# A fused attention-read, routed-expert and dense network kernel: supertiles filled by expert order, the first one prepared inside the last slots, one table word per slot

**Trace summary.** One profiled execution on the slowest core, in us unless ns is written; L12 is line 12 of the kernel. 1 busy time (PEld: TensorE's weight loads), 2 busy tenths in 40 slices (PEclk: granted clock), 3 DMA queues, 4 the chain that ended last, 5 costly groups with the idle time before them and its releaser, 6 DMA issues.

```text
span 1481.6 us, 20361 instructions
## 1 busy us (share of the span) xinstructions
PE 1379.0 (93%) x6421; PEld 1122.7 (76%) x6422; DVE 575.8 (39%) x1005; ACT 313.7 (21%) x643; POOL 346.3 (23%) x270
## 2 busy tenths in 40 slices
PE   7888479999999999983999999999999999999997
PEld 5556358888888888872788888878788888888886
DVE  6777511222222222224444444444434444444343
ACT  4555211222222222222112111111211111111111
POOL 2445244103587361464401010010100101000000
PEclk9999679999999999995999999999999999999999
DMA  6887278612355342443101000010100101001000
GB/s 218 258 260 247 67 234 272 224 42 99 113 182 172 99 142 71 143 149 113 43 0 57 0 27 30 0 57 0 57 0 0 57 0 57 0 0 43 1 29 15
DMA packets 72929, 132.52 MB, mean 89 GB/s; under 512 B 9384, under 2 KB 29864, under 8 KB 72904
## 3 DMA queue, kind: packets, MB, share of 16 engines
q1 hardware_dynamic: 53080, 83.16, 16.7%
q0 software_dynamic: 8304, 28.06, 6.3%
q10 hardware_dynamic: 11520, 20.98, 4.4%
HBM read 93.31 MB, written 38.80 MB: 89 GB/s over the span
## 4 chain that ended last, share of the span: by engine, by line
PE 84%; DVE 8%; DMA 3%; issue 2%; ACT 1%; SPq 1%; POOL 0%; DVEq 0%; ACTq 0%; POOLq 0%
PE PS L713 24%; PE PS L725 24%; PE PS L623 14%; PE PS L653 14%; PE PS L644 2%; PE PS L527 2%; DMA work<-in_stateT 2%; PE PS L607 1%; PE PS L490 1%; DVE work L982 1%; DVE operands L1177 1%; DVE work L1169 1%; DVE work L1171 1%; DVE logits L1001 1%; DVE operands L1161 1%
## 5 line engine op out<-in xcount | busy, mean ns | idle before, releaser
L725 PE MATMUL PS<-weights,operands 128*128 128x512 f32 x1632 | 396.9, 391 | 3.7 <-DVE operands L1177 3.7
L713 PE MATMUL PS<-operands,weights 128*128 128x512 f32 (+1 forms) x1728 | 395.3, 379 | 2.0 <-DVE operands L1161 2.0
L713 PEld LDWEIGHTS PS<-operands,weights 128*128 128x128 f32 x1728 | 314.7, 189 | 64.1 <-DVE operands L1161 2.4
L725 PEld LDWEIGHTS PS<-weights,operands 128*128 128x128 f32 x1632 | 303.5, 188 | 69.3 <-DVE operands L1177 5.3
L902 ACT ACTIVATE operands<-work 128x512 fp32r<-128x512 f32 (+1 forms) x144 | 87.7, 609 | 635.6 <-DVE work L1171 635.6
L623 PE MATMUL PS<-weights,operands 128*128 x888 | 217.0, 401 | 5.0 <-issue 3.1
L1169 DVE TENSOR_SCALAR work<-PS 128x512 f32<-128x512 f32 (+1 forms) x144 | 95.2, 661 | 315.4 <-PE PS L713 315.4
L653 PE MATMUL PS<-weights,operands 128*128 x888 | 213.5, 396 | 2.7 <-POOL weights L403 2.4
L623 PEld LDWEIGHTS PS<-weights,operands 128*128 128x128 f32 x888 | 167.4, 192 | 40.8 <-issue 6.1
L653 PEld LDWEIGHTS PS<-weights,operands 128*128 128x128 f32 x888 | 165.0, 189 | 36.7 <-issue 3.1
L472 POOL DMA_INDIRECT work<-y_slots,place x34 | 32.5, 957 | 611.0 <-PE PS L700 582.8
(11 more groups left out here) (146 smaller groups left out, 827.6 us busy)
## 6 DMA issues: line engine op xcount, KB each, us to landing
raw_weights<-in_w SPq DMA_DIRECT2D x24, 512.0 KB, 3.4
work<-in_w SPq DMA_DIRECT2D x24, 512.0 KB, 3.3
y_slots<-work ACTq DMA_DIRECT2D x41, 256.0 KB, 2.1
x_slots<-work SPq DMA_DIRECT2D x39, 256.0 KB, 3.7
work<-x_slots ACTq DMA_DIRECT2D x39, 256.0 KB, 2.7
out<-work SPq DMA_DIRECT2D x34, 256.0 KB, 4.2
work<-in_xT SPq DMA_DIRECT2D x16, 512.0 KB, 4.1
work<-in_x SPq DMA_DIRECT2D x16, 512.0 KB, 4.9
```

The lines of the kernel that those rows point to most:

```text
L713: mm = pe.matmul(PS[:, 2 + f % 2, 0:n], W[:, c0:c0 + P], y[:, k, 0:n], start=(k == 0 and y is yTh and w == W1H), stop=(k == KD - 1 and w = ...
L725: mm = pe.matmul(PS[:, 4 + t, :], g[f % 2][:, t * P:(t + 1) * P], W[:, c0:c0 + DM], start=(f == 0 and g is gh and w == W2H), stop=(f == 15 ...
```

**Old kernel.**

- median of 3 runs: 1481.92 us (1480.43 to 1483.44)
- the profiled execution's own time: 1483.53 us, span 1481.6 us
- PE busy: 1379.0 us, 93%
- DVE, ACT, POOL busy: 575.8, 313.7, 346.3 us
- mean granted TensorE clock: 0.968

**Reference program.**

```python
def _attn_ref(x, state):
    scale = 1.0 / np.sqrt(D)
    xread = np.matmul(softmax(scale * np.matmul(x, state.transpose(0, 1, 3, 2))), state)
    sread = np.matmul(softmax(scale * np.matmul(state, x.transpose(0, 1, 3, 2))), x)
    return np.concatenate([xread, sread], axis=2)

def _moe_ref(x, expert_emb, tau, w1, w2):
    ...
    expert_idx = np.argmax(logits, axis=1)
    ...
    gate_w = probs[np.arange(N), expert_idx]
    for e in range(E):
        mask = expert_idx == e
        h = np.maximum(x[mask] @ w1[e], 0.0)
        out[mask] = gate_w[mask, None] * (h @ w2[e])
    return out

def _moe2_ref(x, w_in, w_out):
    h = x @ w_in
    relu6 = np.clip(h + 3.0, 0.0, 6.0)
    return (h * relu6 / 6.0) @ w_out
```

**Patch.** Tokens of the dense network are taken in compact order by expert (`sorted_at`) instead of the order of the output. Three words for each token (its row in `y_slots`, its row of the output, its gate) are scattered to `by_expert` in that order, 128 tokens an instruction, and read back. The results are stored by an indirect DMA of GpSimd, where SyncE stored them directly. The rows of supertile 0 are gathered and scaled by GpSimd ahead of the split of set 8, once the first 11 slots are stored; its turns and splits are placed among the last slots. The first half's weight buffer of the dense network and its second half's are split one after the other, ahead of the other gathers. `tile_ends` and `tile_wslot` are gone: the slot's one word gives the expert, the weights' offset and whether it is used. Supertile 0 is written out on its own on TensorE, with other PSUM banks for its first two steps.

```diff
         logits = sb("logits", [P, TILES, E])
         sumsq = sb("sumsq", [P, TILES, QUADS])
-        gate = sb("gate", [P, TILES])
-        place = sb("place", [P, TILES], I32)
+        token_words = sb("token_words", [P, TILES, 3], I32)
+        place, out_row, gate = (token_words[:, :, 0], token_words[:, :, 1], token_words[:, :, 2].bitcast(F32))
+        sorted_at = sb("sorted_at", [P, TILES], I32)
+        sorted_words = sb("sorted_words", [P, TILES, 3], I32)
+        sorted_gate = sorted_words[:].bitcast(F32)
         slot_token = sb("slot_token", [P, SLOT_TILES], I32)
         tile_expert8 = sb("tile_expert8", [1, SLOT_TILES], I32)
-        tile_wslot = sb("tile_wslot", [1, SLOT_TILES], I32)
-        tile_ends = sb("tile_ends", [1, SLOT_TILES], I32)
         last_tile = sb("last_tile", [1, E], I32)
...
         clip = [n2(S) for _ in range(2)]
         hact = [n2(S) for _ in range(2)]
         res = [n2(DM) for _ in range(4)]
-        yTh = ops[:, 0:2048].rearrange("p (k c) -> p k c", k=KD)
-        yTl = ops[:, 2048:4096].rearrange("p (k c) -> p k c", k=KD)
-        gh = [ops[:, 4096 + 1024 * i:4608 + 1024 * i] for i in range(2)]
+        yTh = [ops[:, 1024 * i:512 + 1024 * i] for i in (3, 4, 5, 0)]
+        yTl = [ops[:, 512 + 1024 * i:1024 + 1024 * i] for i in (3, 4, 5, 0)]
+        gh = [ops[:, 1024 * i:512 + 1024 * i] for i in (1, 2)]
         assert n2.at <= WORK - 2 * RAW
-        gl = [ops[:, 4608 + 1024 * i:5120 + 1024 * i] for i in range(2)]
+        gl = [ops[:, 512 + 1024 * i:1024 + 1024 * i] for i in (1, 2)]
         PS = ctx.enter_context(nc.psum_tensor("PS", [P, 8, 512], F32))
...
-            def store_out(s, tiles):
-                for t in range(tiles):
-                    if t % 2 == 0:
-                        sp.wait_ge(res_act, 2 * s + t // 2 + 1)
-                    else:
-                        sp.wait_ge(res_dve, 2 * s + t // 2 + 1)
-                    if tiles == TPB:
-                        dst = out.rearrange("(b r) c -> b r c", b=B)[bass.ds(s, 1), t * P:(t + 1) * P, :]\
-                            .rearrange("a p c -> (a p) c")
-                    else:
-                        dst = out.rearrange("(b r) c -> b r c", b=B)[4 * t:4 * t + 4, S:S + NS, :]
-                    sp.dma_start(dst, res[t]).then_inc(out_stored[t], 16)
-
-            with sp.Fori(0, B) as s:
-                store_out(s, TPB)
-            store_out(B, TILES - XTILES)
-            for t in range(TPB):
...
                       allow_small_or_imprecise_dtypes=True).then_inc(consts, 1)
             pool.iota(token_p[:], [[0, 1]], base=0, channel_multiplier=1,
                       allow_small_or_imprecise_dtypes=True).then_inc(consts, 1)
+            pool.iota(out_row[:, 0:XTILES].rearrange("p (b t) -> p b t", t=TPB), [[S + NS, B], [P, TPB]], base=0,
+                      channel_multiplier=1).then_inc(rows_made, 1)
+            for i in range(P // NS):
+                pool.wait_ge(rows_made, 1 + i)
+                pool.iota(out_row[i * NS:(i + 1) * NS, XTILES:TILES], [[P // NS * (S + NS), TILES - XTILES]],
+                          base=S + i * (S + NS), channel_multiplier=1).then_inc(rows_made, 1)
+            pool.wait_ge(rows_made, 1 + P // NS)
...
                 pool.indirect_dma_start(xs[j] if j < 2 else gat[j % 4], None, x_rows,
                                         bass.IndirectOffsetOnAxis(ap=slot_token[:, j:j + 1], axis=0))\
                     .then_inc(xs_first[j] if j < 2 else gathered[j % 4], 16)
+
+            pool.wait_ge(tokens_sorted, 1)
+            for t in range(TILES):
+                pool.indirect_dma_start(by_expert, bass.IndirectOffsetOnAxis(ap=sorted_at[:, t:t + 1], axis=0),
+                                        token_words[:, t], None).then_inc(words_stored, 16)
+            pool.wait_ge(words_stored, 16 * TILES)
+            pool.dma_start(sorted_words[:], by_expert.rearrange("(t p) c -> p t c", p=P)).then_inc(words_in, 16)
             pool.wait_ge(tables_made, 2)
             for n_set in range(2, E):
                 end = pool.value_load(last_tile[0:1, n_set - 2:n_set - 1], min_val=0, max_val=SLOT_TILES)
                 split_set(n_set, n_set % 2, end)
             end = pool.value_load(last_tile[0:1, E - 2:E - 1], min_val=0, max_val=SLOT_TILES)
+            reach = TPB + E - 1
+
+            def gather_y(s, tiles):
+                for t in range(tiles):
+                    j = 4 * s + t
+                    pool.indirect_dma_start(yg[t], None, y_slots[0:reach * P] if s == 0 else y_slots,
+                                            bass.IndirectOffsetOnAxis(ap=sorted_words[:, j, 0:1], axis=0))\
+                        .then_inc(yg_in[t], 16)
+
+            def store_out(s, tiles):
+                for t in range(tiles):
+                    pool.wait_ge((res_act, res_dve)[t % 2], 2 * s + t // 2 + 1)
+                    pool.indirect_dma_start(out, bass.IndirectOffsetOnAxis(ap=sorted_words[:, 4 * s + t, 1:2], axis=0),
+                                            res[t], None).then_inc(out_stored[t], 16)
+
+            pool.wait_ge(words_in, 16)
+            for i in range(4):
+                pool.wait_ge(slots_stored[i], 16 * len([j for j in range(2, SLOT_TILES) if j % 4 == i]))
+            for i in range(2):
+                pool.wait_ge(y_stored[i], 16 * ((reach + 1 - i) // 2))
+            gather_y(0, TPB)
+            for t in range(TPB):
+                pool.wait_ge(yg_in[t], 16)
+                pool.tensor_scalar(yg[t], yg[t], sorted_gate[:, t, 2:3], None, ALU.mult).then_inc(yg_scaled, 1)
             split_set(E, 0, end)
+            split_set(E + 1, 1, SLOT_TILES)
             for i in range(2):
                 pool.wait_ge(y_stored[i], 16 * ((SLOT_TILES + 1 - i) // 2))
-
-            def gather_y(s, tiles):
-                wait_count(pool, pe_ty, 2 * s)
-                for t in range(tiles):
-                    pool.indirect_dma_start(yg[t], None, y_slots,
-                                            bass.IndirectOffsetOnAxis(ap=place[:, 4 * s + t:4 * s + t + 1], axis=0))\
-                        .then_inc(yg_in[t], 16)
-
-            gather_y(0, TPB)
-            split_set(E + 1, 1, SLOT_TILES)
-            for s in range(1, B):
-                gather_y(s, TPB)
-            gather_y(B, TILES - XTILES)
+            pool.wait_ge(pe_ty_first, KD)
+            gather_y(1, TPB)
+            for s in range(B):
+                store_out(s, TPB)
+                if s + 2 <= B:
+                    pool.wait_ge(pe_ty, 2 * (s + 1))
+                    gather_y(s + 2, TPB if s + 2 < B else TILES - XTILES)
+            store_out(B, TILES - XTILES)
+            for t in range(TPB):
+                pool.wait_ge(out_stored[t], 16 * (B + (1 if t < TILES - XTILES else 0)))
...
+            def slot_words(j):
+
+                need = pe.value_load(tile_expert8[0:1, bass.ds(j, 1)], min_val=0, max_val=CHUNKS * E)
+                return need, (need & CHUNKS) * (WSLOT // CHUNKS)
             def first_products(j):
-                off = pe.value_load(tile_wslot[0:1, bass.ds(j, 1)], min_val=0, max_val=WSLOT)
-                need = pe.value_load(tile_expert8[0:1, bass.ds(j, 1)], min_val=0, max_val=8 * E)
-                ends = pe.value_load(tile_ends[0:1, bass.ds(j, 1)], min_val=0, max_val=E)
-                pe.wait_ge(xth_made, j + 1)
-                pe.wait_ge(xtl_made, j + 1)
-                wait_count(pe, relu_done, 2 * j)
+                need, off = slot_words(j)
                 def product(k, x, w, n):
                     return pe.matmul(PS[:, 1 + n, :], x[:, k], W[:, bass.ds(off + (w + k * FE + n * 512), 512)],
                 terms = [(k, x, w, n) for k in range(KD) for x, w in ((xTh, W1H), (xTh, W1L), (xTl, W1H))
                          for n in range(2)]
-                with pe.If(ends < E):
+                pe.wait_ge(xth_made, j + 1)
+                pe.wait_ge(xtl_made, j + 1)
+                wait_count(pe, relu_done, 2 * j)
+                with pe.If(need < E * CHUNKS):
                     for i, term in enumerate(terms):
                         if i % 6 == 0:
                             pe.wait_ge(w_ready, need + (i // 6 + 1))
...
                 turn_hidden(j - 1)
                 first_products(j)
-            with pe.Fori(1, SLOT_TILES // 2) as pair:
+            def turn_first(k):
+
+                if k == 0:
+                    for t in range(TPB):
+                        pe.wait_ge(yg_scaled, t + 1)
+                wait_count(pe, ytl_made, (0, 0, 1, 3)[k])
+                for t in range(TPB):
+                    mm = pe.transpose(PS[:, 6 + k % 2 * (k < 2), t * P:(t + 1) * P], yg[t][:, k * P:(k + 1) * P], ident[:])
+                mm.then_inc(pe_ty_first, 1)
+
+            with pe.Fori(1, LAST // 2) as pair:
                 both(2 * pair, 0)
                 both(2 * pair + 1, 1)
-            both(SLOT_TILES - 1, 0)
+            turn_x(LAST, 0)
+            second_products(LAST - 2)
```

(143 more changed lines are left out.)

**Estimate beforehand.** TensorE was taken as busy without a break in the slots and dense network, so only its gaps could give time. Terms 19.5 + 5 - 6 - 1.5 = 17 us less gave about 1465 us, range 1458 to 1472.

**Outcome.** The edit saved 1.8% of the run time.

The changed kernel took 1456.49 us (median of 4, 1454.91 to 1458.52) against 1481.18 us for the kernel before in the same call: 24.7 us less, a ratio of 0.9821 with a 95% interval of 0.9804 to 0.9838. The forecast was 1465, with a range of 1458 to 1472, so the change brought about 8 us more than forecast.

What follows compares the result with a forecast made beforehand.

Steps and rivals of the forecast that it cites:

- The gap between the slots and the dense network: TensorE, last slot's final product to first large dense product: supertile 0 prepared early removes about 19.5 of 19.7 us.
- Turns among the slots: Tail of the slots: supertile 0's sixteen turns, their splits and a stop before the next turn cost 6 us.
- In the full slots these loads are hidden.: Full slots: loading three table words costs TensorE no time there, so one word gains nothing.
- the single table word: Unused slots, before small products: one word loaded instead of three saves 5 us in all.
- about eight stops: TensorE's stops on issue in the unused slots: each loses 0.7 us, then the ScalarE and VectorE chain limits.
- The two small costs: Longer VectorE chain ahead of slot 0 and last store by GpSimd: together they add about 1.5 us.
- GpSimd's new work: GpSimd's idle time: 43 us of scatters leave 34 us for reading back; 17.86 us holds early gathers and scalings.
- The way in which the kernel would have become slower: Scatter and read back over 100 us, expert 2's weights late, TensorE stands some 50 us: about 1515 us; slower, chance 0.04.

**Why the prediction was right in its direction and 8 us short.**

**The gap between the slots and the dense network** was the main cause, as forecast. The forecast said that with supertile 0 gathered, scaled and turned early, 19.5 us between the last small product and the first large one would go. The traces show 19.72 us before and 0.12 after. Two thirds of it is the early gather and scaling: with nothing prepared early, but all else as changed, the gap is 19.2 us; with the gather and scaling early and the turns after the last slot it is 6.1. The times of these two kernels, on the same chip, are 1471.11 and 1461.55 us, 9.6 apart and not 13.1. A part of the difference came back behind the gap: from the first large product to the third `mlp_up` the kernel with the early gather took 12.3 and 13.8 us in two traces, the one without it 10.4. The changed kernel itself took 1456.49 and 1458.17 us in two other calls, 13 to 15 us less than with nothing prepared early.

**Turns among the slots.** The forecast charged 6 us for supertile 0's turns and splits inside the tail of the slots. From the last full slot's second products to the last small product the changed kernel took 23.7 and 25.1 us in two traces, against 18.6 and 19.4 with the turns moved out: 4.3 to 6.5 us, so the term was about right. But moved out the turns cost only 6.1 us before the first large product, so placing them inside gained no measurable time: side by side on one chip the medians were 1458.17 us inside and 1455.72 outside, with runs that spread by 4 and 8 us. Whether a gain of 2 us hides there stays open.

**The step that failed: "In the full slots these loads are hidden."** The forecast gave the single table word, which replaces three in front of each slot's products, 5 us in the unused slots and nothing elsewhere. The word was worth about twice that. With the three words put back, the changed kernel took 1468.13 us, 10.0 and 11.6 us over its own two medians; with the single word and nothing else of the change, the kernel before took 1473.89, 9.9 us less by the ratio (6.4 to 13.5).

In the unused slots the term came out. From the end of the last full slot's products, at the turn behind them, to the last small product the kernel before went from 19.55 us to 13.80 with the single word, 5.75 us less; the same stretch of the changed kernel is 5.0 and 6.4 us shorter than with the words put back. That the sum of 5 us fitted was in part luck: the forecast had about eight stops losing 0.7 us each, where there were five that lost 8.2 us in all (8.9 to 0.7), and 2.7 of that came back as longer waits for VectorE's subtraction.

What was missed lies in the slots that are used. The trace of the kernel before had it in view (start us, duration us, TensorE's first products of slot 1 and second products of the last full slot):

```profile
206.47 8.34 PE L623 MATMUL PS<-weights,operands 128*128 x24 [2.91 <-issue]
...
656.32 7.05 PE L653 MATMUL PS<-weights,operands 128*128 x24 [2.40 <-POOL weights L403]
```

- From slot 0's second products to those of the last full slot the three words cost 3.0 and 3.8 us in two pairs of traces (441.3 against 438.3, 442.3 against 438.5). About 1.5 us of it is the stop of 2.40 us above, which became 0.77 to 0.94. The profile names GpSimd's weights as its releaser. But with the single word alone the products started at 653.78 us, ahead of the end of the split in question (652.80 + 2.38), so they did not need it. The rest is in the next few slots behind slot 0, where a slot takes 12.29 us with one word: two took 13.21 and 12.66 in the kernel before, and four took 2.2 us too much in all with the words put back. All later full slots take 12.29 us with three words too, so there the loads are hidden, as forecast.
- The last full slot's second products themselves took 7.05 and 7.33 us with three words and 5.73 to 5.76 with one, 1.3 to 1.6 us more, at a lower granted clock (0.80 and 0.77 against 1.00).
- Slots 0 and 1 cost 1 to 4 us more with three words, from slot 0's first turn to its second products (24.0 against 20.0, 22.6 against 21.7 and 20.4). Here slot 1's first products stood 2.91 and 1.83 us on issue with three words and 1.03 to 1.31 us with one. The granted clock differs between executions here, so the size is loose.

Together these are 6 to 8 us that the forecast put at nothing, and the measured gain is 8 us over the forecast. Summed over its stretches the word is worth 13 to 14 us by the traces, a little over the timed 10 to 12; slot 0's first turn, which waits for a gather and not for the words, starts between 190.5 and 195.5 us in the eight traces, so single executions can't settle it closer.

**The two small costs.** The forecast set 1.5 us for a longer VectorE chain ahead of slot 0 and for the last store by GpSimd. The store costs 1.2 us: from the last product group to the end of the span 12.0 us against 10.8. The chain costs nothing that can be seen: it ends at 189.97 us, ahead of slot 0's first turn at 190.49, and slot 0's first products start 3.03 us after that turn, 2.92 before.

**GpSimd's new work** was forecast to lie in its idle time, and does: 34 scatters in 43 us and the read back issued by 324 us, with 23.16 us still idle before the next weights; the early gathers and scalings leave 5.82 us. The way in which the kernel would have become slower, small pieces that take over 100 us, did not come: they took 8.2 us beyond the scatters.

The sum, with the measured sizes: 19.6 for the gap, 10 to 12 for the word, less 4 to 6 for the turns among the slots and 1.2 for the store, is 22 to 26 us, where 24.7 was measured and 17 forecast.

**What to carry to other kernels.**

Where one stage's end must be stored, gathered and reshaped before the next stage can start, look for an order of the next stage's work whose first part is complete much earlier; the gather and scaling of that part then fit into idle time of another engine, and that was worth 9.6 us here, more than any placing of the turns that follow. Loads of control words in front of a branch cost nothing in most of the full slots here, where 12.29 us of work lie between them, but they cost several us in the first slots, at the end of the full ones and among the unused ones. So a claim that they are hidden has to be checked slot by slot, at the start and the end of the loop above all. Before small instructions count the stops on issue in the view of waits and take the full stop as the price, down to the next dependence (here VectorE's subtraction, which returned 2.7 of 8.2 us). A short chain outside a loop may cost no more than the same chain woven into it.

**What the runs showed of the hardware beyond that.**

**One stop and the clock.** The last full slot's second products, 24 matrix products each time, started after a stop of 2.40 us in the two kernels with three table words for each slot and of 0.77 to 0.94 us in the six traces of kernels with one. The view by windows of the kernel before over these products, and of the changed kernel (us, busy us of PE, PEld, DVE, ACT and POOL, granted clock, DMA share, GB/s):

```profile
656.30:664.10 7.80, 7.78 (x32) 6.34 (x32) 0.60 (x1) 0.20 (x1) 7.56 (x6) 0.82 0.46 155
```

```profile
650.60:657.10 6.50, 6.49 (x32) 5.38 (x32) 1.39 (x3) 0.96 (x3) 6.34 (x5) 1.00 0.47 155
```

The granted clock was 0.82 (0.79 with the three words put back in the changed kernel), so part of the stretch ran at the lower of the two levels, 1.2 GHz, and the rest at 2.4: in the kernel before it was 0.50 from 656.3 to 658.0 us and 1.00 from 660.0 on. The products took 7.05 us (7.33), against 5.73 to 5.76 at 1.00 in the traces with the single word. So with the longer stop came 1.3 to 1.6 us more than its own length. The Trainium skill, TensorE: Matmul & The Clock Gate, "What's actually happening", says that a gate sets the array's clock by how busy it has been recently; these rows agree.

**VectorE beside GpSimd.** In the kernel before, VectorE's scaling of supertile 0 took 0.49 us for the first tile and more for those that ran while GpSimd split weights:

```profile
689.41 0.49 DVE L1154 TENSOR_SCALAR work<-work,gate 128x512 f32<-128x512 f32 x1 [5.76 <-DMA work<-y_slots,place]
690.91 1.17 DVE L1154 TENSOR_SCALAR work<-work,gate 128x512 f32<-128x512 f32 x1 [1.01 <-DMA work<-y_slots,place]
692.33 3.40 DVE L1154 TENSOR_SCALAR work<-work,gate 128x512 f32<-128x512 f32 x2 [0.26 <-DMA work<-y_slots,place]
...
932.86 1.67 DVE L1154 TENSOR_SCALAR work<-work,gate 128x512 f32<-128x512 f32 x4
```

That is 1.17 us for the second tile and 1.70 for each of the last two, against 0.42 in a later supertile, when GpSimd was idle. I estimate from these rows that up to 3 us of the old gap was this. The Trainium skill, SBUF — State Buffer, "SBUF: two separate sides", says that a VectorE operation in a two-port mode, or with two SBUF inputs beside a GpSimd operation that reads SBUF, and the GpSimd operation take a shared pair of ports in turn, each for its whole length. These rows agree, as does the subtraction with two SBUF inputs in the changed kernel, which took 1.91 us beside one of GpSimd's splits and 0.69 where GpSimd was idle.
